# GpSimd copies the attention tiles' prefixes, ScalarE copies the state bank with its halves exchanged, and VectorE rotates in two operations instead of three

## What was changed

- The copies of the prefixes into Pc from the fourth tile on (`further`, 21 of them) leave ScalarE; GpSimd does them in its own loop, each when the keys and queries made from the same buffer three tiles earlier are done.
- ScalarE gets `exchanged`: two copies of 64 partitions that bring psD into Z2 with its halves exchanged.
- VectorE multiplies Z2 in place by the imaginary part in one operation on all partitions (`crossed`). Both products wait for ScalarE's copies. The sign of `ends` now belongs to the destination's half.
- On VectorE the keys of the tile after next come ahead of the rotation, and the error term ahead of the sum St.
- TensorE's next update of psD waits for ScalarE's copies (s_sw) in place of VectorE's second product. One semaphore is merged into another (s_rc into s_rk), so the counts of s_rk rise by one; those hunks are left out below.

```diff
--- before.py
+++ after.py
@@ -746,7 +746,7 @@
                     for s in range(2):
                         for r in range(2):
                             gp.tensor_scalar(ends[half(r), s, h, first:first + w], eb[half(h), s, 0:w],
-                                             -1.0 if s > r else 1.0, None, ALU.mult).then_inc(s_ends, 1)
+                                             -1.0 if s and r else 1.0, None, ALU.mult).then_inc(s_ends, 1)
                             n += 1
                             gp.wait_ge(s_ends, n)
 
@@ -755,8 +755,14 @@
             ends_of(A, DC, 0, 0)
 
             def chunks():
-                gp.wait_ge(s_mv, 16 * 12 * (L // SPREAD))
-                ends_of(A2, RC, DC, 8)
+                for i in range(3, NT):
+                    if i == DT:
+                        gp.wait_ge(s_mv, 16 * 12 * (L // SPREAD))
+                        ends_of(A2, RC, DC, 8)
+                    gp.wait_ge(s_qu, i - 2)
+                    gp.wait_ge(s_ku, i - 2)
+                    gp.tensor_copy(Pc[:, i % 3].rearrange("p s (c h t) -> p s c h t", c=PAIRS, h=2), pview(i, 0, L)
+                                   ).then_inc(s_pc, 1)
 
             def steps():
                 gp.sem_inc(s_st, NT - B)
@@ -939,13 +945,6 @@
 
             def chunks():
 
-                def further(i):
-                    act.wait_ge(s_qu, i - 2)
-                    act.wait_ge(s_ku, i - 2)
-                    if i == DT:
-                        act.wait_ge(s_mv, 16 * 12 * (L // SPREAD))
-                    gathered(i)
-
                 def turned(i):
                     if closes(i):
                         return
@@ -954,6 +953,16 @@
                         act.wait_ge(s_ds, updates(i - 1))
                     act.copy(KT[:, :, :], psT[:, :, :]).then_inc(s_kT, 1)
 
+                def exchanged(i):
+                    if closes(i):
+                        return
+                    act.wait_ge(s_ds, updates(i))
+                    if i >= 1:
+                        act.wait_ge(s_st, updates(i - 1))
+                    for s in range(2):
+                        last = act.copy(Z2[half(s)], psDv[half(1 - s)])
+                    last.then_inc(s_sw, 1)
+
                 def columns(i):
                     act.wait_ge(s_yy, i + 1)
                     if i >= 1:
@@ -984,12 +992,11 @@
                         columns(i - 1)
                     if i + 3 < NT:
                         invert(i + 3)
+                    exchanged(i)
                     if i >= 1:
                         rows(i - 1)
                     if i + 1 < NT:
                         turned(i + 1)
-                    if i + 4 < NT:
-                        further(i + 4)
                     if i >= 1:
                         store(i - 1)
                     if i + 4 < NT:
@@ -1337,14 +1344,15 @@
                 def rotated(i):
                     cols = slice(i * PAIRS, (i + 1) * PAIRS)
                     dve.wait_ge(s_ends, 16 if i >= DT else 8)
-                    dve.wait_ge(s_ds, updates(i))
+                    dve.wait_ge(s_sw, updates(i))
                     if i >= 1:
                         dve.wait_ge(s_st, updates(i - 1))
                     dve.tensor_tensor(Z1[:, :], psDv, bc(ends[:, 0, :, cols], 3, D), ALU.mult).then_inc(s_z1, 1)
-                    for s in range(2):
-                        r = half(1 - s)
-                        last = dve.tensor_tensor(Z2[half(s)], psDv[r], bc(ends[r, 1, :, cols], 3, D), ALU.mult)
-                    last.then_inc(s_z2, 1)
+
+                def crossed(i):
+                    cols = slice(i * PAIRS, (i + 1) * PAIRS)
+                    dve.wait_ge(s_sw, updates(i))
+                    dve.tensor_tensor(Z2[:, :], Z2[:, :], bc(ends[:, 1, :, cols], 3, D), ALU.mult).then_inc(s_z2, 1)
 
                 def state(i):
                     dve.wait_ge(s_z1, updates(i))
@@ -1366,14 +1374,15 @@
                 divided(2)
                 for i in range(NT):
                     masked(i)
-                    if not closes(i):
-                        rotated(i)
                     if i + 2 < NT:
                         keys(i + 2)
                     if not closes(i):
-                        state(i)
+                        rotated(i)
+                        crossed(i)
                     if i + 3 < NT:
                         error(i + 3)
+                    if not closes(i):
+                        state(i)
                     if i + 2 < NT:
                         queries(i + 2)
                     if i + 3 < NT:
@@ -1687,7 +1696,7 @@
                     pe.wait_ge(s_v[i % VB], 16 * (i // VB + 1))
                     if i >= 1:
                         pe.wait_ge(s_z1, updates(i - 1))
-                        pe.wait_ge(s_z2, updates(i - 1))
+                        pe.wait_ge(s_sw, updates(i - 1))
                         pe.wait_ge(s_st, updates(i - 1))
                     for n in range(H):
                         h, c = n // PAIRS, n % PAIRS
...
```

More of the change, by code:

```diff
@@ L312, in build @@
         s_z2 = sem("s_z2")
+        s_sw = sem("s_sw")
         s_st = sem("s_st")
@@ L333, in pview @@
             return x[:, :, t0:t1, 0:2, n * PAIRS:(n + 1) * PAIRS].rearrange("p h t s c -> p s c h t")
-        s_rc = sem("s_rc")
         s_rk = sem("s_rk")
@@ L768, in _ @@
             io = dict(allow_small_or_imprecise_dtypes=True)
-            gp.iota(desc[:, :, :], pattern=[[-1, E], [0, NT]], base=E, channel_multiplier=0, **io).then_inc(s_rc, 1)
+            gp.iota(desc[:, :, :], pattern=[[-1, E], [0, NT]], base=E, channel_multiplier=0, **io).then_inc(s_rk, 1)
             gp.memset(carry[:, :, :], 1.0).then_inc(s_rk, 1)
-            gp.wait_ge(s_rk, 1)
+            gp.wait_ge(s_rk, 2)
             gp.memset(carry[:, :, 0:1], 0.0)
             gp.memset(ltri[:, :], 0.0).then_inc(s_rk, 1)
-            gp.wait_ge(s_rk, 2)
+            gp.wait_ge(s_rk, 3)
             gp.affine_select(out=ltri[:, :], in_=ltri[:, :], compare_op=ALU.is_ge, fill=-1.0,
@@ L976, in store @@
                         act.dma_start(dst[i * P:(i + 1) * P, :], xs[:, u].rearrange("p c h d -> p (c h d)")).then_inc(s_xw[u], 16)
-                further(3)
                 turned(0)
@@ L1474, in _ @@
             then(dve.tensor_tensor(d[:, :, :], lgt, bc(best[:, :], 2, E), ALU.subtract))
-            dve.wait_ge(s_rc, 1)
+            dve.wait_ge(s_rk, 1)
             then(dve.scalar_tensor_tensor(out=w[:, :, :], in0=d[:, :, :], scalar=0.0,
@@ L1481, in _ @@
             then(dve.tensor_tensor(by_expert(oh), desc[:, :, :], bc(mark[:, :], 1, E), ALU.is_equal))
-            dve.wait_ge(s_rk, 2)
+            dve.wait_ge(s_rk, 3)
             then(dve.tensor_tensor_scan(line(inc), carry[:, :, :].rearrange("p e t -> p (e t)"), line(oh), 0.0,
@@ L1485, in _ @@
             then(dve.memset(one_e[:, :], 1.0))
-            dve.wait_ge(s_rk, 4)
+            dve.wait_ge(s_rk, 5)
             dve.wait_ge(s_rank, 1)
@@ L1567, in _ @@
                 dve.memset(x[:, :, SL:SLOT].bitcast(F32), 0.0)
-            dve.wait_ge(s_rk, 5)
+            dve.wait_ge(s_rk, 6)
             dve.wait_ge(s_ntile, 1)
@@ L1802, in _ @@
                 spin(1)
-            pe.wait_ge(s_rk, 3)
+            pe.wait_ge(s_rk, 4)
             pe.wait_ge(s_r, 7)
```

## What the kernel has to compute

```python
mag = sqrt(a_re**2 + a_im**2)                  # B, H, S, D = 4, 8, 768, 48
scale = minimum(mag, 0.999) / (mag + 1e-6)
ar, ai = a_re * scale, a_im * scale
for t in range(S):                             # S_re, S_im: D x D per batch and head
    S_re, S_im = ar[t] * S_re - ai[t] * S_im + outer(k[t], v[t]), ar[t] * S_im + ai[t] * S_re
    y[t] = q[t] @ S_re
```

## Where the time went without the edit

| what | value |
|---|---|
| time, median of 3 runs | 935.34 us (932.54 to 935.34) |
| profiled execution: time, span | 933.79 us, 932.0 us |
| busy over the span: PE, VectorE, ScalarE, GpSimd | 86%, 67%, 51%, 12% |
| attention stage, 160 to 185 us: PE, VectorE, ScalarE, GpSimd busy, of 25 us | 23.58, 24.67, 18.36, 0.00 us |
| same stretch: granted TensorE clock | 1.00 |
| ScalarE's copy of one tile's prefixes (21 of 1024 columns) | 1998 ns each |

### Profiler output for the unedited kernel

The page is one execution under the profiler, slowest core; times in us unless marked ns, Lnnn a source line. Parts: engine busy times, 40 slices in busy tenths (PEclk is TensorE's granted clock), DMA queues, the critical chain, the costliest instruction groups (busy, mean ns, idle before and its releaser), DMA issues.

```text
span 932.0 us, 14795 instructions
## 1 busy us (share of the span) xinstructions
PE 801.2 (86%) x4815; PEld 691.7 (74%) x4815; DVE 627.6 (67%) x1107; ACT 476.3 (51%) x801; POOL 111.3 (12%) x154
## 2 busy tenths in 40 slices
PE   3555505989899996799999899999999999999998
PEld 2333304878788895799999788888888888888886
DVE  5999998989999966678877666434444444443433
ACT  8988856767777723546555533333333233232322
POOL 4000001001000002455544600000000000000000
PEclk9555656999999998799999999999999999999999
DMA  8811115778777874986775430200300300000000
GB/s 245 265 24 20 19 19 152 234 227 243 240 225 236 251 254 173 320 285 225 265 269 207 119 52 1 56 13 1 68 0 0 68 0 0 34 1 1 34 0 34
DMA packets 112167, 113.69 MB, mean 122 GB/s; under 512 B 66493, under 2 KB 83670, under 8 KB 111734
## 3 DMA queue, kind: packets, MB, share of 16 engines
q1 hardware_dynamic: 99026, 89.84, 32.9%
q10 hardware_dynamic: 9060, 12.60, 3.8%
q0 software_dynamic: 4032, 10.63, 3.5%
HBM read 73.57 MB, written 17.71 MB: 98 GB/s over the span
## 4 chain that ended last, share of the span: by engine, by line
PE 47%; DMA 8%; issue 4%; DVE 3%; POOL 2%; ACT 0%; POOLq 0%; SPq 0%; DVEq 0%; ACTq 0%
PE psD L1829 7%; PE psD L1828 7%; PE psD L1830 7%; PE psT L1828 5%; PE psT L1829 5%; PE psT L1830 5%; DMA gsl<-gates,sidx 4%; DMA final<-xres,sidx 3%; PE psS L1829 3%; PE psS L1828 3%; PE psS L1830 3%; POOL xres L791 1%; POOL gsl L806 1%; DMA xg<-rows,tabi 1%; PE psS L1731 1%
## 5 line engine op out<-in xcount | busy, mean ns | idle before, releaser
L1627 DVE TENSOR_TENSOR r<-rl 128x512 f32<-128x512 f32 x96 | 66.5, 692 | 138.4 <-ACT rl L1111 138.4
L1111 ACT ACTIVATE rl<-psD 128x512 f32<-128x512 f32 x96 | 57.5, 599 | 195.7 <-PE psD L1830 194.8
L1828 PE MATMUL psD<-xlT_hi,wi_hi 128*128 128x512 f32 x288 | 113.6, 394 | 2.8 <-DVE xlT_lo L1320 2.8
L1829 PE MATMUL psD<-xlT_lo,wi_hi 128*128 128x512 f32 x288 | 114.2, 396 | 0.0
L1830 PE MATMUL psD<-xlT_hi,wi_lo 128*128 128x512 f32 x288 | 112.3, 390 | 0.0
L1320 DVE TENSOR_TENSOR h_lo<-r,h_hi 128x512 fp32r<-128x512 f32 x96 | 66.5, 692 | 65.9 <-ACT h_hi L1114 65.9
L1114 ACT CAST h_hi<-r 128x512 fp32r<-128x512 f32 x96 | 59.6, 620 | 73.3 <-DVE r L1627 73.3
L1829 PE MATMUL psT<-h_lo,wo_hi 128*128 128x512 f32 x192 | 75.6, 394 | 0.0
L1828 PE MATMUL psT<-h_hi,wo_hi 128*128 128x512 f32 x192 | 75.3, 392 | 0.0
L1830 PE MATMUL psT<-h_hi,wo_lo 128*128 128x512 f32 x192 | 74.5, 388 | 0.0
L1828 PEld LDWEIGHTS psD<-xlT_hi,wi_hi 128*128 128x128 f32 x288 | 54.5, 189 | 16.0 <-issue 3.2
(11 more groups left out here) (243 smaller groups left out, 1996.6 us busy)
## 6 DMA issues: line engine op xcount, KB each, us to landing
w1r<-in_moe_w SPq DMA_DIRECT2D x9, 1536.0 KB, 7.3
qk<-in_qkh SPq DMA_DIRECT2D x24, 512.0 KB, 4.2
w2r<-in_moe_w SPq DMA_DIRECT2D x8, 1536.0 KB, 7.4
A<-in_decay SPq DMA_DIRECT2D x16, 576.0 KB, 4.8
Kt<-Ku SPq DMA_DIRECT2D x88, 96.0 KB, 3.1
Qt<-Qu SPq DMA_DIRECT2D x88, 96.0 KB, 2.4
vs<-in_vh SPq DMA_DIRECT2D x24, 256.0 KB, 4.8
rows<-xs ACTq DMA_DIRECT2D x24, 192.0 KB, 3.9
```

The costliest lines, as they stand in the source:

```text
L1111: nc.scalar.activation(rl[:, :], bank[4 + n % 2], ACT.Relu).then_inc(s_rl, 1)
L1627: dve.tensor_tensor(r2[:, n % 2, :], rl[:, :], rl[:, :], ALU.mult).then_inc(s_r2, 1)
L1828: pe.matmul(out, left[0], right[0], start=first, stop=False)
L1829: pe.matmul(out, left[0], right[1], start=False, stop=False)
```

## Expected

VectorE was taken to bound the attention stage; about 11 us saved against 38 or 17 us of copy holds gave net 27 or 6 us slower, middle plus 17: 952 us, 8 times in 10 between 927 and 968.

## Measured

Change in run time: +1.0%.

The kernel with the change took 942.8 us (median of 4 runs, 942.6 to 943.4) against 934.8 us before: a ratio of 1.0103, 95% interval 1.0074 to 1.0131, so 7 to 12 us slower. (Of the four runs before, three were known ahead of the prediction, with a median of 935.3 us; in 25 runs of the kernel before, taken later with the experiments, the median was 933.6 us.) The ratios in this document are of fast executions alone: 4 of those 25, and one of the ten with the later release, took over 1.5% longer than the fastest of their kernel.

A forecast was written before the change was run, and what follows sets the result against it.

The forecast's parts named there:

- this exclusion: Attention stage: GpSimd's SBUF reads and VectorE operations with two SBUF inputs take turns on an exclusive port, first come first.
- The saving: Attention stage: one rotation over all partitions costs about one half's 0.555 us; about 11 us leave VectorE, 6 to 9 kept.
- The estimate of a copy from one of 192 columns: GpSimd's prefix copy of 1024 columns: about 1.8 us, at the rate of 0.337 us for 192 columns.
- a full hold: Every copy holds VectorE for its whole 1.8 us: 21 copies cost 38 us against 11 saved, net 27 us.
- one partly hidden beside the mask: Part of each copy runs beside the mask, which reads PSUM: about 0.8 us held each, 17 us in all, net 6.
- The step that failed: VectorE sets the attention stage's pace, operations back to back: an update tile takes 8.21 us from mask to mask.
- the middle of plus 17 us: Whole kernel: a value taken between net 27 and net 6 us slower, giving 952 us; slower had chance 0.70.

The follow-up runs named there:

- the later release: The changed kernel with each GpSimd copy released one step later, by VectorE's sum of the squares, so it starts beside the mask: 934.4 us, ratio 1.0008 to the kernel before.

## Review

### Why the prediction was right, and where its size was off

**The cause.** The kernel became slower because GpSimd's copies hold VectorE up. A copy reads SBUF, and a VectorE operation with two inputs in SBUF that comes up while it runs gets done only after it; each copy is released when VectorE ends the query product, and so runs just where VectorE comes to such operations. The next of them, the two scale products that multiply a tile's keys and queries by a factor, went from 0.76 to 2.37 us in the tiles, 1.61 us held per tile, while the rotation saved 0.57 us: a tile of 8.21 us became 9.24. With the same copies added to the old kernel, into a tile nobody reads, the pair took 2.36 us and the kernel 957.9 us; with a write of 2.39 us in their place the pair took 0.76 us and the kernel 934.5 us, as before. With the changed kernel's copies started beside the mask of the scores, one of whose inputs lies in PSUM, it took 934.4 us instead of 942.8. The prediction had read this exclusion from two rows of the old trace: a VectorE operation of 0.46 us that ended just behind a GpSimd operation, where two of that width take 0.51 us together. The runs confirm it, so the direction was forecast for the right reason. The Trainium skill (SBUF — State Buffer, Who interferes with whom) states this lock, and that an instruction which only writes on GpSimd is outside it; these runs agree with both, with 2.37 us and 0.76 us.

**The saving.** It was said that one rotation on all partitions would cost about as much as one on half of them, and that VectorE would lose about 11 us of work. Right: 22.2 us of such operations became 11.0. It was also said that 6 to 9 us of this would be kept if the copies held nothing. With the new rotation alone, the copies left on ScalarE, the kernel took 927.8 us, 0.65% less than before (interval 0.3 to 1.0%), about 6 us; so the figure is right at its lower end by the times. The profiles do not show it for the attention stage: its result came only 2.6 us earlier, because VectorE began to wait for the keys' transfer, 11.3 us in place of 0.3. The rest lies in the stage behind, whose length varies for a cause not found (below).

**The size of the hold.** The estimate of a copy from one of 192 columns, 1.8 us, was near: 1.97 us beside the mask. The forecast then took a middle between a full hold (38 us, net 27 us slower) and one partly hidden beside the mask (17 us, net 6). The hold was nearly full: 33.5 us in the groups that grew (30.7 in the scale products, and twice 1.4) against 11.2 saved, 22 us net in these groups; VectorE's busy time over the whole execution rose by 20.4. No part hid beside the mask, because GpSimd got its turn between the VectorE operation that makes the factor (inv) and the scale products behind it, and the copy was over before the mask began (184.77 against 185.93 us).

**The step that failed.** The prediction took VectorE's operations in the attention stage to be back to back, so that what the copies held, less what the rotation saved, would lengthen the kernel in full. That was read from one update tile, near 185 us, and holds for that stretch, not for the stage. The windows of the kernel before (start and end, length, then busy time of PE, PEld, VectorE, ScalarE, GpSimd):

```profile
160.00:185.00 25.00, 23.58 (x239) 22.24 (x239) 24.67 (x37) 18.36 (x28) 0.00 (x0) 1.00 0.73 218
185.00:210.00 25.00, 20.93 (x204) 19.60 (x200) 22.53 (x33) 16.75 (x26) 0.00 (x0) 0.93 0.77 231
...
235.00:260.00 25.00, 22.24 (x219) 20.77 (x220) 21.88 (x31) 17.27 (x24) 0.00 (x0) 0.93 0.73 232
```

From the first tile's mask to the twentieth's VectorE had 8.8 us idle, 4.2 of them listed as waits for transfers; after the change 2.3 us were left. These 6.5 us took in part of the 19.4 us by which VectorE's work grew there, so the stretch grew by 13.0. The same shows with the copies added to the old kernel: VectorE's work in this stretch grew by 29.9 us, the stretch by 23.0, and 1.9 us of idle time were left. At the end of the stage, whose last tiles have no copies, the attention's result came 12.6 us later. So the middle of plus 17 us was too low for what VectorE got to do (22 us net) and too high for the time, because the idle time that would take it in was left out; the measured plus is 8 us by the medians, 7 to 12 by the interval. That the two errors partly cancelled was luck, and the stated range, 927 to 968 us, held a gain as well as a loss, so that the time lies in it says little.

**What stays open.** The profiled span grew by 8.8 us, 3.8 less than the attention stage. The expert stage behind it, from TensorE's first transpose of gathered rows (xg) to its first product of ohT with xl, took 148.5 us in the profile before and 144.6 after. Of these 3.9 us, 3.1 are time in which TensorE was idle (4.6 us before, 1.5 after), at the same granted clock of 0.97. But in the kernel with the added write, whose program for that stage is that of before, it took 144.5 us, and 152.3 with the added copies. So it varies by more than this difference without a change of its own, its cause stays open, and the measured plus of 8 us may be off by some of it. Nor was a GpSimd instruction run that reads densely: the copies read with a step of up to 576 bytes, and whether a dense read of the same length holds VectorE as long is not shown.

### What to carry to other kernels

An operation moved to an idle GpSimd was free for VectorE here only where VectorE read at most one operand from SBUF (the mask, 1.22 us beside a copy as without), or where GpSimd didn't read (the write of 2.39 us): time a GpSimd copy for VectorE's operations on PSUM, by the semaphore that releases it. When VectorE's operations grow without having been changed, look at what GpSimd runs in the same microseconds; the hold (2.37 us instead of 0.76) is counted as busy time and shows in no list of waits. And add up the idle time of the bottleneck over the whole stage before a cost per tile is multiplied by the tiles.

### What the runs showed of the hardware

A gap of 0.03 us between two VectorE records was enough for GpSimd to take its turn. With a write on GpSimd in place of the copy, the operation inv ends at 189.19 us (188.50 plus 0.69) and the scale products start at 189.22; in the changed kernel, with the same 0.03 us between the two records, the copy came in ahead of the scale products in 19 of 21 tiles. The other two copies held the operations p and err.

GpSimd seems to wait as well: released beside inv, which has two inputs in SBUF and kept its 0.69 us, the copy lasted 2.32 us, and beside the mask 1.97. The 0.35 us more are read as its own wait for inv; no run shows this apart.

The copy released beside the mask ran while the keys' product, two inputs in SBUF, came up 1.07 us before the copy's end. The product then ended 1.09 us behind the copy, where it takes 1.22 us alone: next to nothing of it ran beside the copy. The Trainium skill (SBUF — State Buffer, SBUF: two separate sides) says that whichever of the two engines starts first has the shared ports for its whole instruction; these times agree.
